# An overflow table loaded by another queue, and a re-ordered attention loop, in a gated attention and mixture-of-experts kernel

## The diff under test

The load of the overflow table leaves the SP queue. GpSimd's queue now issues it, after its own wait for the table's writes, in slot 3 of phase 0 and slot 1 of phase 2. GpSimd and VectorE wait for it only in the second slot of a dynamic pair. The arithmetic of the table is cut in two halves in different places, phase 0's positions are ready a slot earlier, and its 24 writes are spread over four slots (5, 7, 7, 5) rather than three of 8. The small products that make the token lists are done in four sixes between the chunks of the second product, not in one piece behind it. In the attention, q and k are loaded three units ahead, and v and they before the store of x; the six copies of the tail of `A` go one per unit. `operands` is split in three, the mask standing between the second and the third part. GpSimd's `nrm` waits for a unit's scores, and that of unit 0 is made by VectorE; ScalarE squares a unit further ahead, behind the inversion. The final waits for the scatters move from GpSimd to SP.

```diff
@@ attention, SP
+                def next_qk(u, par):
+                    sp.wait_ge(operands_ready, u + 1)
+                    sp.sem_inc(sp_carrier, 1)
+                    load_qk(sp, u, par)
+
+                def next_v(u, par):
+                    sp.wait_ge(units_done, u + 1)
+                    sp.sem_inc(sp_carrier, 1)
+                    load_v(sp, u, par)
+
+                def place_tail(n, lanes, rows):
                     packed = slice(n // 2 * TAIL, (n // 2 + 1) * TAIL)
                     sp.dma_start(A[rows, :, PACKED:SEG, :], A[lanes, :, packed, :]).then_inc(tail_placed, 16)
 
-                with sp.Fori(0, UNITS // 2 - 1) as i:
+                next_qk(2, 0)
+                for u, (lanes, rows) in enumerate(tail_pieces(D)):
+                    next_v(u + 2, u % 2)
+                    next_qk(u + 3, 1 - u % 2)
+                    store(u, u % 2)
+                    place_tail(u, lanes, rows)
+                with sp.Fori(3, UNITS // 2 - 2) as i:
                     for par in range(2):
                         u = sp.snap(i * 2 + par)
-                        sp.wait_ge(operands_ready, u + 3)
-                        sp.sem_inc(sp_carrier, 1)
-                        load_qk(sp, u + 2, par)
-                        sp.wait_ge(units_done, u + 3)
-                        sp.sem_inc(sp_carrier, 1)
-                        load_v(sp, u + 2, par)
+                        next_v(u + 2, par)
+                        next_qk(u + 3, 1 - par)
                         store(u, par)
@@ attention, GpSimd
-                with pool.Fori(0, UNITS) as u:
+                pool.wait_ge(squared, 2)
+                pool.tensor_tensor(nrm[0:ROWS, 1], sqs[0:ROWS, 0], sqs[0:ROWS, 1], ALU.add).then_inc(norm_ready, 1)
+                with pool.Fori(2, UNITS) as u:
                     pool.wait_ge(squared, u + 1)
-                    pool.wait_ge(operands_ready, u + 1)
+                    pool.wait_ge(scores_ready, u * 2 - 2)
@@ attention, ScalarE
-                act.preload_act_table_set("natural_log_exp_and_others")
-                act.wait_ge(pair_ready, 1)
                 for u in range(2):
                     squares(u)
                     invert(u, u)
+                squares(2)
+                act.wait_ge(pair_ready, 1)
...
                             turn_keys(u, par)
-                            squares(u + 2)
                             rows_out(u, 1 - par, i * 16 + 16)
                             invert(u + 2, par)
+                            squares(u + 3)
                             keep_y(u, par)
@@ attention, VectorE
-                operands(0, 0, 64)
+                turned_q(0, 0, 64)
+                dve.wait_ge(squared, 1)
+                dve.tensor_tensor(nrm[0:ROWS, 0], sqs[0:ROWS, 0], sqs[0:ROWS, 1], ALU.add).then_inc(norm_ready, 1)
+                first_k(0, 0)
+                turned_k(0, 0)
...
-                            operands(u + 1, 1 - par, i * 64 + 64 * (par + 1))
+                            turned_q(u + 1, 1 - par, i * 64 + 64 * (par + 1))
+                            first_k(u + 1, 1 - par)
                             mask(u, par)
+                            turned_k(u + 1, 1 - par)
                             carry(u)
@@ mixtures, SP
-                if ph.dynamic and slot.at == 3:
-                    sp.wait_ge(ph.overflow_stored, 16 * UNITS)
-                    sp.dma_start(ph.lists[:, E:, :, :].rearrange("p j s e -> p (j s e)"), ph.table
-                                 ).then_inc(ph.overflow_loaded, 16)
@@ mixtures, GpSimd
-                pool.wait_ge(ph.overflow_loaded, 16)
-                pool.sem_inc(pool_carrier, 1)
...
-                if (ph.n, slot.at) in ((0, 1), (0, 2), (0, 3)):
-                    store_overflow(ph, range(slot.at * 8 - 8, slot.at * 8))
+                if (ph.n, slot.at) == (2, "close1"):
+                    pool.drain()
+                if slot.at == "loop" and slot.b == 1:
+                    pool.wait_ge(ph.overflow_loaded, 16)
+                    pool.sem_inc(pool_carrier, 1)
+                if (ph.n, slot.at) == (0, 0):
+                    store_overflow(ph, range(0, 5))
...
+                if (ph.n, slot.at) == (0, 3):
+                    store_overflow(ph, range(19, UNITS))
                 if (ph.n, slot.at) == (1, 7):
                     store_overflow(phases[2], range(0, 8))
                 if (ph.n, slot.at) in ((2, 0), (2, 1)):
                     store_overflow(ph, range(slot.at * 8 + 8, slot.at * 8 + 16))
+                if (ph.n, slot.at) in ((0, 3), (2, 1)):
+                    pool.wait_ge(ph.overflow_stored, 16 * UNITS)
+                    pool.sem_inc(pool_carrier, 1)
+                    pool.dma_start(ph.lists[:, E:, :, :].rearrange("p j s e -> p (j s e)"), ph.table
+                                   ).then_inc(ph.overflow_loaded, 16)
@@ mixtures, TensorE
+                    if 1 <= f <= UNITS // CHUNK:
+                        units = range((f - 1) * CHUNK, f * CHUNK)
+                        if (ph.n, slot.at) == (0, "close0"):
+                            list_tokens(phases[1], 0, 2, ENTRY, listed, units)
+                        if (ph.n, slot.at) == (1, 0):
+                            list_tokens(phases[1], 2, 5, GATE, gated, units)
+                        if (ph.n, slot.at) == (1, 5):
+                            list_tokens(phases[2], 0, 5, ENTRY, listed, units)
@@ mixtures, VectorE
-                if not isinstance(slot.j, int):
-                    dve.wait_ge(ph.overflow_loaded, 16)
...
+                if at == (1, 6):
+                    overflow_slots(phases[2])
                 if at == (1, 7):
-                    overflow(phases[2])
+                    overflow_places(phases[2])
+                if slot.at == "loop" and slot.b == 1:
+                    dve.wait_ge(ph.overflow_loaded, 16)
```

More of the change, by code:

```diff
@@ L166, in store @@
                                  ).then_inc(x_stored[par], 16)
-                for n, (lanes, rows) in enumerate(tail_pieces(D)):
+                def next_qk(u, par):
[7 more added lines that the diff above has]
+                def place_tail(n, lanes, rows):
                     packed = slice(n // 2 * TAIL, (n // 2 + 1) * TAIL)
                     sp.dma_start(A[rows, :, PACKED:SEG, :], A[lanes, :, packed, :]).then_inc(tail_placed, 16)
-                with sp.Fori(0, UNITS // 2 - 1) as i:
+                next_qk(2, 0)
[5 more added lines that the diff above has]
+                with sp.Fori(3, UNITS // 2 - 2) as i:
                     for par in range(2):
                         u = sp.snap(i * 2 + par)
-                        sp.wait_ge(operands_ready, u + 3)
-                        sp.sem_inc(sp_carrier, 1)
-                        load_qk(sp, u + 2, par)
-                        sp.wait_ge(units_done, u + 3)
-                        sp.sem_inc(sp_carrier, 1)
-                        load_v(sp, u + 2, par)
-                        store(u, par)
-                for u in range(UNITS - 2, UNITS):
+                        next_v(u + 2, par)
+                        next_qk(u + 3, 1 - par)
+                        store(u, par)
+                next_v(UNITS - 2, 0)
+                next_qk(UNITS - 1, 1)
+                store(UNITS - 4, 0)
+                next_v(UNITS - 1, 1)
+                for u in range(UNITS - 3, UNITS):
                     store(u, u % 2)
@@ L254, in _ @@
                     invert(u, u)
-                for low, high in PAIRS:
+                squares(2)
+                act.wait_ge(pair_ready, 1)
+                for low, high in ((0, PAIRS[0][1] - 1), (PAIRS[0][1] - 1, UNITS // 2 - 2)):
                     if low > 0:
@@ L261, in _ @@
                             turn_keys(u, par)
-                            squares(u + 2)
                             rows_out(u, 1 - par, i * 16 + 16)
                             invert(u + 2, par)
+                            squares(u + 3)
                             keep_y(u, par)
                             spread_state(u, par)
-                for u in range(UNITS - 2, UNITS):
+                for u in range(UNITS - 4, UNITS):
                     turn_keys(u, u % 2)
-                    rows_out(u, 1 - u % 2, 16 * (UNITS // 2))
+                    rows_out(u, 1 - u % 2, 16 * (u // 2 + 1))
+                    if u < UNITS - 2:
+                        invert(u + 2, u % 2)
+                    if u == UNITS - 4:
+                        squares(UNITS - 1)
                     keep_y(u, u % 2)
@@ L284, in _, with both, turned_q, first_k @@
                 dve.memset(start[:, 4:5], 0.0).then_inc(operands_ready, 2)
-                def operands(u, par, loads):
+                def both(u):
+                    return A[0:ROWS, :, bass.ds(u * G, G), :].rearrange("p j g t -> p j (g t)")
+                def turned_q(u, par, loads):
                     dve.wait_ge(qk_loaded[par], loads)
                     dve.wait_ge(units_done, u + 1)
```

(70 more changed lines are left out.)

## What the kernel has to compute

```python
for t in range(S):                      # attention, per batch and head
    S_re, S_im = ar*S_re - ai*S_im + outer(k[t], v[t]), ar*S_im + ai*S_re
    y[t] = q[t] @ S_re                  # (ar, ai): a, cut to magnitude 0.999
# first mixture, of the tokens with x @ w_skip > 0
e = argmax(x @ w_gate); p = softmax(x @ w_gate)[e]
x = x + p * (relu(x @ w1[e]) @ w2[e])
# second mixture, of all tokens
e = argmax(xn @ en.T / tau); p = softmax(xn @ en.T / tau)[e]
out = p * (relu(x @ w1b[e]) @ w2b[e])
```

## Where the time went without the edit

| what | value |
|---|---|
| time, median of 3 runs | 902.03 us (896.06 to 902.19) |
| profiled execution, own time / span | 896.44 us / 894.5 us |
| busy: PE, DVE, ACT, POOL | 700.5 us (78%), 655.6 us (73%), 523.5 us (59%), 287.1 us (32%) |
| attention on TensorE | 177.94 us (first transposes) to 390 us, 24 units |
| 232 to 282 us (attention) | PE busy 46.70, DVE busy 45.94, granted clock 1.00 |
| 480 to 523 us (phase 0, slots 3 and 4) | PE busy 26.05, granted clock 0.79 |
| 608 to 727 us (phase 1) | PE busy 119.00, granted clock 0.99 |
| 785 to 803 us (phase 2) | PE busy 16.13, granted clock 1.00 |
| starts of the second product of phase 0's first slots | 425.41, 444.23, 463.05 us |
| the same of its slots 5 and 6 | 539.77, 558.59 us |

### Profiler output for the unedited kernel

The page is one execution under the profiler, slowest core; times in us unless marked ns, Lnnn a source line. Parts: engine busy times, 40 slices in busy tenths (PEclk is TensorE's granted clock), DMA queues, the critical chain, the costliest instruction groups (busy, mean ns, idle before and its releaser), DMA issues.

```text
span 894.5 us, 18217 instructions
## 1 busy us (share of the span) xinstructions
PE 700.5 (78%) x6788; PEld 661.2 (74%) x6788; DVE 655.6 (73%) x1266; ACT 523.5 (59%) x757; POOL 287.1 (32%) x234
## 2 busy tenths in 40 slices
PE   0424431099999899956999479999999999999993
PEld 0313221098888788846999479999999999989992
DVE  5799999769988898965769056756788566567650
ACT  6788986557777577634466065445665455445530
POOL 4000000212122111104288546653234326885220
PEclk9766565589999999976999779999999999999997
DMA  6122120563333323246664276557765666657610
GB/s 173 44 76 80 41 66 0 68 102 88 88 97 88 88 79 106 80 62 224 228 233 124 63 263 211 186 191 222 240 215 173 204 217 197 206 176 241 235 50 17
DMA packets 80440, 123.93 MB, mean 139 GB/s; under 512 B 15082, under 2 KB 62678, under 8 KB 80192
## 3 DMA queue, kind: packets, MB, share of 16 engines
q1 hardware_dynamic: 71680, 106.53, 39.6%
q0 software_dynamic: 8704, 16.67, 5.5%
HBM read 111.35 MB, written 13.84 MB: 140 GB/s over the span
## 4 chain that ended last, share of the span: by engine, by line
PE 39%; issue 5%; POOL 5%; DMA 3%; ACT 1%; SPq 0%; POOLq 0%; DVE 0%; ACTq 0%; DVEq 0%
PE banks L1220 18%; PE banks L1235 17%; POOL over_table L1132 3%; DMA raw<-w2a 2%; PE banks L1195 1%; PE banks L1202 1%; PE banks L1205 1%; POOL out L1123 1%; POOL mix_rows L1094 1%; PE banks L1187 1%; DMA raw<-w1a 1%; DMA mix_rows<-xbuf,lists 0%; POOL mix_kept L1107 0%; ACT w_hi L824 0%; DMA over_table<-mix_record,mix_position 0%
## 5 line engine op out<-in xcount | busy, mean ns | idle before, releaser
L1235 PE MATMUL banks<-mix_hT_hi,w_hi 128*128 128x240 f32 x576 | 163.9, 284 | 18.4 <-DVE mix_hT_lo L1509 18.4
L1220 PE MATMUL banks<-mix_xT_hi,w_hi 128*128 128x240 f32 x576 | 164.4, 285 | 3.2 <-DVE mix_xT_lo L1518 3.2
L1220 PE MATMUL banks<-mix_xT_lo,w_hi 128*128 128x240 f32 x576 | 160.4, 279 | 0.0
L1220 PE MATMUL banks<-mix_xT_hi,w_lo 128*128 128x240 f32 x576 | 160.1, 278 | 0.0
L1235 PE MATMUL banks<-mix_hT_lo,w_hi 128*128 128x240 f32 x576 | 159.7, 277 | 0.0
L1235 PE MATMUL banks<-mix_hT_hi,w_lo 128*128 128x240 f32 x576 | 159.0, 276 | 0.0
L1235 PEld LDWEIGHTS banks<-mix_hT_hi,w_hi 128*128 128x128 f32 x576 | 110.0, 191 | 19.0 <-DVE mix_hT_lo L1509 19.0
L660 PE MATMUL banks<-sq,ident 128*128 128x288 f32 x104 | 47.9, 641 | 90.1 <-ACT sq L580 90.1
L1509 DVE SCALAR_TENSOR_TENSOR mix_hT_lo<-banks,mix_hT_hi 128x480 fp32r<-128x480 f32 x96 | 62.7, 653 | 73.4 <-ACT mix_hT_hi L1280 73.4
L1220 PEld LDWEIGHTS banks<-mix_xT_hi,w_hi 128*128 128x128 f32 x576 | 111.0, 193 | 3.6 <-issue 3.6
L1220 PEld LDWEIGHTS banks<-mix_xT_lo,w_hi 128*128 128x128 f32 x576 | 111.0, 193 | 0.0
(11 more groups left out here) (217 smaller groups left out, 1534.3 us busy)
## 6 DMA issues: line engine op xcount, KB each, us to landing
raw<-w1b SPq DMA_DIRECT2D x16, 1536.0 KB, 7.6
raw<-w2b SPq DMA_DIRECT2D x16, 1536.0 KB, 7.0
raw<-w1a SPq DMA_DIRECT2D x8, 1536.0 KB, 7.4
raw<-w2a SPq DMA_DIRECT2D x8, 1536.0 KB, 7.9
ring<-a SPq DMA_DIRECT2D x9, 864.0 KB, 4.9
qk<-q SPq DMA_DIRECT2D x48, 96.0 KB, 2.3
qk<-k SPq DMA_DIRECT2D x48, 96.0 KB, 2.2
vt<-v SPq DMA_DIRECT2D x24, 192.0 KB, 2.3
```

Of the source, the lines that this page charges most:

```text
L1220: last = pe.matmul(pU[g % TURNS][:, n * N:(n + 1) * N], w1p[m][:, b, c, f * P:(f + 1) * P], xT[s][:, c, 0:N], start=(c == 0 and (s, m) == ...
L1235: last = pe.matmul(turned(c)[:, 0:N], w2p[m][:, b, f, c * P:(c + 1) * P], hT[s][:, f, 0:N], start=(f == 0 and c % 2 == 0 and (s, m) == PAS ...
```

## On the chip

The edit saved 4.6% of the run time.

The changed kernel took 858.81 us (857.70 to 859.66), beside 900.34 us for the kernel before in the same comparison: ratio 0.954 (95% interval 0.950 to 0.959), 4.6% faster. The profiled execution took 857.70 us, its span 855.9 us.

A forecast was written before the change was run, and what follows sets the result against it. Outside the start, TensorE was taken to bound the kernel. The terms gave 902.0 - 20 - 10 - 4 + 2 = 870 us, or 864 from the profiled 896.4; the forecast was 867 us, range 857 to 880.

The forecast's parts named there:

- The main cause: Phase 0, slots 3 and 4: TensorE stands 17 us behind the blocked SP queue, plus 3 us lower clock; 20 us gained.
- What came back: Phase 2: GpSimd, already late, gets a wait and a load behind its last writes; about 2 us lost.
- The attention: Attention: mask ahead of ks and sum beside the mask remove most of TensorE's 11.8 us mask wait; 10 us gained.
- the cap of 10 us: Attention: gain not more than 10 us, as VectorE is nearly as full as TensorE (45.94 of 50 us).
- The start: First transposes, at 177.94 us, come about 4 us earlier without table load, GpSimd's sum and its collision.
- The list products: Small products making the token lists: cost the same wherever they stand, so no term in the sum.
- The strongest rival: Later ks and loads miss TensorE, 24 times 1.5 us; phase 2 wait costs 10 us; about 915 us; slower: chance 0.02.
- the first gain: The sum's first term: 20 us gained in phase 0 by ending TensorE's stop and the lower clock around it.

## Looking back

### Why the prediction was right, and where its parts were not

The forecast was 867 us, with a range of 857 to 880 us; 858.8 us was measured. The direction and the main cause were right. The gain was 41.5 us by the medians (38.6 us by the spans of the two profiled executions), where 33 to 35 us had been forecast. That it came so near owes something to luck: the parts were off by 8.0 us at the end, 4.5 us in the attention and 1.6 us at the list products one way, and by 6.9 us of new stops and 0.8 us at the start the other way.

**The main cause: the table's load blocked the SP queue.** Said: TensorE stands 17 us in phase 0, since the overflow table's load and the next weights wait in one queue for GpSimd's writes; with the slower clock around it 20 us are to be had. Measured: slots 0 to 5 took 114.4 us before, 17.0 us of them standing and 3.1 us by the lower clock, and 94.3 us after, 20.0 us less. With the load alone put back on SP, they took 113.7 us, because the weights of slot 5 were issued at 490.5 us in place of 468.2, and TensorE stood 15.2 us. Starting the writes a slot earlier and waiting for the table later, which the forecast named beside the queue, give nothing alone. Whether the move off the queue would have done it without the later waits was not run: VectorE had waited 16.1 us for the table at the same place.

**What came back.** Said: about 2 us, in phase 2 alone, because GpSimd gets a wait and a load behind its last writes. The mechanism was right and the term was mis-sized; it was also left out for phase 0. It leaned on a wait of 2.5 us for gathered rows that was read as one of phase 2, and that lies ahead of slot 0 (it ends at 409.8 us); the longest in phase 2 was 0.5 us. Measured: 4.7 us more in slots 5 to 9 and 4.2 us more in slots 16 to 23. GpSimd is blocked for 5.56 and 5.17 us, its gather and scatter come late, and TensorE stands; in phase 2 the granted clock is 0.66 in the window of the stop. With the load moved two slots later in phase 2, slots 16 to 23 fell by 5.2 us, and with it on SP both losses vanished. For phase 0 a later load on GpSimd's queue was not run.

**The attention.** Said: 10 us, by the mask ahead of ks and the sum beside the mask, and not more because VectorE is nearly as full as TensorE. Measured: 14.5 us (202.9 to 188.4 us from first to last transposes). The step that failed is the cap of 10 us. VectorE got fuller, 47.96 of 50 us in 232 to 282 us where it was 45.94, and TensorE was busy for all 50.00, so that a fuller VectorE did not make it stand (changed kernel; columns: stretch, length, busy us of PE, PEld, DVE, ACT and POOL, granted clock, DMA share, GB/s).

```profile
232.00:282.00 50.00, 50.00 (x695) 45.44 (x696) 47.96 (x63) 38.54 (x83) 7.65 (x6) 1.00 0.39 106
```

Before, eleven of the 22 units behind the first took 8.8 to 11.2 us and eleven 7.98 or 7.99; after, all took 7.98. A first unit of 12.5 us, 22 units of 7.98 us and 0.7 us of the last transposes make 188.8 us, so 14.1 of the 202.9 us were lost, and the change got them all and 0.4 us of the first unit. The waits of 11.8 us that the trace listed were short of that, and the same sum could have been done before the change.

What had held VectorE up were two things, of which the forecast had one: its collisions with GpSimd's sum (10.2 us in all), and its waits for k, which was loaded late (the kernel before, in 185 to 380 us; us in total, times, longest):

```profile
DVE rk L293 <- DMA qk<-k: 14.0, 12, 2.1
```

The two go together: ks was lengthened in 9 of 23 units, each of them one that had begun with a wait for k. In most of the others the sum ran into ks as well, but ks had begun first, and it was the sum that took longer (kernel before):

```profile
211.79 1.22 DVE L302 TENSOR_TENSOR ks<-rk,A 112x1024 f32<-112x1024 f32 x1
212.38 1.77 POOL L193 TENSOR_TENSOR nrm<-sqs 112x512 f32 x1 [8.02 <-ACT sqs L201]
```

No one of the edits is enough. With only the mask put back behind ks the attention took 204.0 us; with only the sum released early 199.0 us; and with only the mask moved, in the kernel before, 201.7 us, a ratio of 0.999. The order and the time of the sum together decide what the sum falls on: ks, then the instruction ahead of it (`rk`), then one of the state. The time that VectorE lost to lengthened instructions and to waits for k, summed over the units, goes with the length of the attention:

| variant | VectorE lost, us | attention, us |
|---|---|---|
| before | 10.2 + 14.0 | 202.9 |
| only the mask moved, in the kernel before | 19.9 + 1.7 | 201.7 |
| mask put back behind ks | 21.2 | 204.0 |
| sum released early | 20.0 | 199.0 |
| changed kernel | 4.9 | 188.4 |

So both the order and the held-back sum are shown to be needed, and the collision with the sum is what VectorE loses when one of them is missing. What the earlier loads add was not isolated: no run took them away, and the wait for k fell to 1.7 us by the order alone.

**The start.** Said: 4 us, without the table load, GpSimd's sum and its collision. Measured: first transposes at 174.8 in place of 177.9 us, 3.2 us, of which 0.4 us lie ahead of the attention. Five other runs with the changed start have them at 174.8 to 177.4 us, so the gain may be as little as 0.5 us. The collision did not go: the instruction ahead of the first ks took 1.71 us beside GpSimd's first sum, before 1.75 us.

**The end.** Nothing was said of it, and this is the largest term that the sum lacks: 8.0 us between slot 23 and the end. The drain of GpSimd in the last but one slot is worth 6.4 us of it: without that line the stretch took 22.9 us in place of 16.5. In the kernel before, the last scatter was issued by 883.5 us and the span ended 11.0 us later; no term of the forecast asks what those 11.0 us were.

**The list products.** Said: the same cost wherever they stand. Measured: 1.6 us less in slots 9 to 16. Before, 24 of them ran in one piece of 3.6 us, and the clock fell right behind it. The row of the piece, the windows of the kernel before, then those of the kernel after, where they run in sixes (PE and granted clock are the columns to read):

```profile
696.16 3.56 PE L1187 MATMUL banks<-mix_entry,mix_spot 128*128 128x80 bf16 x24
```

```profile
696.00:700.00 4.00, 4.00 (x32) 3.38 (x31) 1.60 (x1) 0.80 (x2) 0.81 (x1) 0.97 0.99 368
700.00:704.00 4.00, 4.00 (x24) 4.00 (x24) 0.01 (x1) 0.61 (x2) 0.00 (x0) 0.60 0.97 354
```

```profile
655.00:664.00 9.00, 9.00 (x77) 8.42 (x76) 6.00 (x8) 3.12 (x4) 6.78 (x4) 1.00 0.46 147
664.00:668.00 4.00, 4.00 (x38) 4.00 (x38) 3.05 (x2) 1.37 (x3) 0.00 (x0) 1.00 0.56 219
```

All six traces with the sixes take 126.0 us from slot 9 to 16, the two without them 127.7 us. That the sixes avoid the fall was seen, not isolated: no run put only the one piece back.

**The strongest rival.** Said: later ks and loads miss TensorE in every unit, 24 times 1.5 us, and phase 2 stops it for 10 us, about 915 us. With the first gain alone these terms make 902 - 20 + 36 + 10 = 928 us; 915 needs the other gains as well. The first part did not happen, TensorE did not stand in the attention; the second was 4.1 us of standing.

The page "SBUF — State Buffer" of the Trainium skill, section "Who interferes with whom", says that a VectorE instruction with two SBUF inputs contends with a GpSimd instruction that reads SBUF, and one with at most one SBUF input, outside the 2-port modes, does not. The traces agree: ks (two SBUF inputs) took 2.17 or 2.18 us beside the sum and 1.22 us without it, while the mask, with its scores in PSUM, took 1.22 us beside the sum. Instructions that only overlap the sum in part lie between: `rk` behind the mask took up to 0.91 us in the changed kernel, where it takes 0.68 us alone.

### What to carry to other kernels

A queue that works in order should not hold a wait for another engine's slow writes in front of loads that are due sooner; when such a wait has to stand somewhere, put it where the writes have long landed, since right behind the writes, on another busy queue, it cost 9 us in two phases beside the 20 us that were won. When two engines collide, fixing only the order or only the start time may give nothing: look at which instruction the collision falls on next, and put one there that the collision does not lengthen. Read the time behind the last instruction of the chain too: here a drain one slot earlier, beside other work, took 6.4 us of it away.

### What the runs showed of the hardware

- GpSimd's drain, after many indirect DMAs, took 10.7 us (839.35 to 850.08 us) beside TensorE's last slot. With it there the span ended 2.0 us after the last scatter was issued, without it 9.4 us after.
- In one place the granted clock fell although TensorE did not stand: right behind 24 products of 128x80 in 3.6 us it was 0.60 over 4 us, with PE busy 4.00 of 4.00 us. The two levels are 2.4 and 1.2 GHz, so 0.60 is four fifths of that stretch at the lower one. With the table's load two slots later in phase 2, 3.2 us went off TensorE's waits (4.1 to 0.9 us in 750 to 790 us) and 5.2 us off slots 16 to 23; the rest goes with the clock, 0.66 in the window of the stop and 1.00 without it.
- The last of a row of small indirect writes landed only 5 to 6 us after it was issued (waits of 5.56 and 5.17 us), though most took about 1 us to issue (0.97 to 3.20 us).
- Which of two colliding instructions suffers goes with which began first. In the kernel before, ks took 2.18 us where it began 0.3 to 0.7 us behind GpSimd's sum, and 1.22 us where it began 0.6 to 0.9 us ahead of it; the sum took 1.4 to 1.8 us in both cases, and 1.28 us beside the mask. The loss of VectorE was about 1 us whatever the length of its instruction: 1.22 to 2.18, 0.68 to 1.65 and 0.36 to 1.31 us.
